# Another operand order for the single 128-row tile at an expert's end

### What is the reference?

```python
def _moe2_ref(x, w_gate, w1, w2):
    logits = x @ w_gate
    expert_idx = np.argmax(logits, axis=1)
    ...
    for e in range(E):
        mask = expert_idx == e
        xe = x[mask]
        h = np.maximum(xe @ w1[e], 0.0)
        ye = h @ w2[e]
        out[mask] = gate_w[mask, None] * ye
```

### What was edited?

A unit with `w` = 1 takes functions of its own on TensorE, ScalarE and VectorE. In the first product the 128 rows (`xT_hi`, `xT_lo`) are stationary and w1 moves in two halves of 512 columns; ScalarE applies the relu into `h_sb`, TensorE transposes each half in four 128x128 blocks into PSUM, and ScalarE and VectorE make the high and low parts of hT from there, in halves. The second product's matmuls are the same ones. VectorE's list for such a unit has both `xT_lo_part(u + 1, ...)` ahead of `route_b_next` and the evictions. Units of 256 rows are as before.

```diff
--- before.py
+++ after.py
@@ -161,6 +161,7 @@
         w_hi.append(sb("w_hi1", [P, WCOL], F32R))
         xT_hi, xT_lo = [sb(f"xT_{n}", [P, KT, 2 * P], F32R) for n in ("hi", "lo")]
         hT_hi, hT_lo = [sb(f"hT_{n}", [P, FT, 2 * P], F32R) for n in ("hi", "lo")]
+        h_sb = sb("h_sb", [P, FF])
 
         def xs_block(t):
             return xs_t[:, t * NQ:(t + 1) * NQ, :].rearrange("p a (k c) -> p k a c", c=Q)
@@ -198,6 +199,7 @@
         ps_rank = bank(5, (RT + 1) * E).rearrange("p (t e) -> p t e", e=E)
 
         ps_H = [bank(1), bank(2), bank(3)]
+        ps_HT = [bank(3), bank(0)]
         ps_Y = [bank(4), bank(5)]
         ps_YT = bank(6)
         ps_L = bank(7, 2 * E).rearrange("p (t e) -> p t e", e=E)
@@ -637,7 +639,35 @@
                     act.wait_ge(s_sent2, u * 32 + 16)
                     a.activation(ys_out[:, :, 0:SC], ys[:, :, 0:SC], ACT.Copy).then_inc(s_ysout, 1)
 
+                def relu(u, half, l=l):
+                    act.wait_ge(s_H[l], u * 4 + (2 * half + 1))
+                    a.activation(h_sb[:, half * BANK:(half + 1) * BANK], ps_H[half], ACT.Relu).then_inc(s_HThi[l], 1)
+
+                def hT_hi_half(u, half, l=l):
+                    act.wait_ge(s_H[l], u * 4 + (2 * half + 2))
+                    w = FT // 2
+                    a.activation(hT_hi[:, half * w:(half + 1) * w, 0:P],
+                                 ps_HT[half].rearrange("p (f t) -> p f t", t=P), ACT.Copy).then_inc(s_HThi[l], 1)
+
+                def single(par, pair, u, l=l):
+                    relu(u, 0)
+                    if l == 0:
+                        yT_copy(u, 0)
+                    hT_hi_half(u, 0)
+                    if l == 0:
+                        yT_copy(u, 1)
+                    relu(u, 1)
+                    if l == 0:
+                        send_copy(u)
+                    hT_hi_half(u, 1)
+                    if l == 0:
+                        route_exp(u)
+                    xT_hi_part(u + 1, 0)
+                    xT_hi_part(u + 1, 1)
+
                 def unit(w, par, pair, u, j, u0, l=l):
+                    if w == 1:
+                        return single(par, pair, u)
                     hT_hi_part(u, 0, w)
                     if l == 0:
                         yT_copy(u, 0)
@@ -955,7 +985,32 @@
                     else:
                         v_.memset(away[:, 2:3], 0.0).then_inc(s_ys[l], 1)
 
+                def hT_lo_half(u, half, l=l):
+                    dve.wait_ge(s_HThi[l], u * 4 + (2 * half + 2))
+                    fs = slice(half * FT // 2, (half + 1) * FT // 2)
+                    v_.tensor_tensor(hT_lo[:, fs, 0:P], ps_HT[half].rearrange("p (f t) -> p f t", t=P),
+                                     hT_hi[:, fs, 0:P], ALU.subtract).then_inc(s_HTlo[l], 2)
+
+                def single(par, pair, u, l=l):
+                    hT_lo_half(u, 0)
+                    if l == 0:
+                        take_logits(u)
+                        choose_next(u)
+                    hT_lo_half(u, 1)
+                    rows_T(u + 1, 0)
+                    rows_T(u + 1, 1)
+                    xT_lo_part(u + 1, 0)
+                    xT_lo_part(u + 1, 1)
+                    if l == 0:
+                        route_b_next(u)
+                    evict(u, 0, 1)
+                    evict(u, 1, 1)
+                    dve.wait_ge(s_ys[l], u * 2 + 4)
+                    take_meta(u + 1)
+
                 def unit(w, par, pair, u, j, u0, l=l):
+                    if w == 1:
+                        return single(par, pair, u)
                     hT_lo_part(u, 0, w)
                     hT_lo_part(u, 1, w)
                     split_next(w, l, par, pair, j, 0)
@@ -1185,7 +1240,61 @@
 
                     wait_alone(pe, s_wlo, pair * (2 * PIECES) + (l * E + par + 1) * PIECES)
 
+                def first_of_single(u, half, par, ks, l=l):
+
+                    hi, lo = w1_of(w_hi[par]), w1_of(w_lo[par])
+                    cols = slice(half * BANK, (half + 1) * BANK)
+                    if half == 0:
+                        pe.wait_ge(s_Tlo[l], u * 2 + 2)
+                    for k in ks:
+                        t_.matmul(ps_H[half], xT_hi[:, k, 0:P], hi[:, k, cols], start=(k == 0), stop=False)
+                        t_.matmul(ps_H[half], xT_hi[:, k, 0:P], lo[:, k, cols], start=False, stop=False)
+                        last = t_.matmul(ps_H[half], xT_lo[:, k, 0:P], hi[:, k, cols], start=False, stop=(k == KT - 1))
+                    if ks[-1] == KT - 1:
+                        last.then_inc(s_H[l], 1)
+
+                def h_T(u, half, l=l):
+                    pe.wait_ge(s_HThi[l], u * 4 + (2 * half + 1))
+                    for f in range(FT // 2):
+                        last = t_.transpose(ps_HT[half][:, f * P:(f + 1) * P],
+                                            h_sb[:, half * BANK + f * P:half * BANK + (f + 1) * P], ident[:, :])
+                    last.then_inc(s_H[l], 1)
+
+                def second_of_single(u, par, fs, l=l):
+
+                    hi, lo = w2_of(w_hi[par]), w2_of(w_lo[par])
+                    if fs[0] == 0:
+                        pe.wait_ge(s_ys[l], u * 2 + 1)
+                    for f in fs:
+                        if f % (FT // 2) == 0:
+                            pe.wait_ge(s_HTlo[l], u * 4 + (2 if f == 0 else 4))
+                        t_.matmul(ps_Y[0], hT_hi[:, f, 0:P], hi[:, f, :], start=(f == 0), stop=False)
+                        t_.matmul(ps_Y[0], hT_hi[:, f, 0:P], lo[:, f, :], start=False, stop=False)
+                        last = t_.matmul(ps_Y[0], hT_lo[:, f, 0:P], hi[:, f, :], start=False, stop=(f == FT - 1))
+                    if fs[-1] == FT - 1:
+                        last.then_inc(s_Y[l], 2)
+
+                def single(par, u, l=l):
+                    first_of_single(u, 0, par, range(KT))
+                    if l == 0:
+                        next_T(u, 0)
+                    first_of_single(u, 1, par, range(KT // 2))
+                    h_T(u, 0)
+                    if l == 0:
+                        next_T(u, 1)
+                    first_of_single(u, 1, par, range(KT // 2, KT))
+                    if l == 0:
+                        next_logits(u)
+                    second_of_single(u, par, range(0, 2))
+                    h_T(u, 1)
+                    second_of_single(u, par, range(2, FT // 2 + 2))
+                    if l == 0:
+                        next_ranks(u)
+                    second_of_single(u, par, range(FT // 2 + 2, FT))
+
                 def unit(w, par, pair, u, j, u0, l=l):
+                    if w == 1:
+                        return single(par, u)
                     first_product(u, 0, w, par)
                     if l == 0:
                         next_T(u, 0)
```

### What does the profiler show before the change?

One profiled execution on the slowest core, in us unless ns is written; L12 is line 12 of the kernel. 1 busy time (PEld: TensorE's weight loads), 2 busy tenths in 40 slices (PEclk: granted clock), 3 DMA queues, 4 the chain that ended last, 5 costly groups with the idle time before them and its releaser, 6 DMA issues.

```text
span 1570.5 us, 29990 instructions
## 1 busy us (share of the span) xinstructions
PE 1469.3 (94%) x10718; PEld 1367.0 (87%) x10719; DVE 833.3 (53%) x1714; ACT 537.1 (34%) x802; POOL 189.6 (12%) x173
## 2 busy tenths in 40 slices
PE   7999999999992999999999999965999999999996
PEld 7999999999991988898989989864988988999995
DVE  5677777676762545636446545433335555334532
ACT  4455445444551414323324324123123233122310
POOL 1001101100135000101011100011101111001100
PEclk9999999999995999999999999986999999999998
DMA  3443324323315123414442323124144134144111
GB/s 99 122 141 90 124 75 133 113 77 126 106 35 213 27 95 94 138 47 143 141 146 81 97 86 90 41 72 157 47 145 149 37 135 149 47 155 148 44 42 40
DMA packets 127926, 159.04 MB, mean 101 GB/s; under 512 B 54284, under 2 KB 101388, under 8 KB 119696
## 3 DMA queue, kind: packets, MB, share of 16 engines
q1 hardware_dynamic: 115984, 125.03, 26.2%
q0 software_dynamic: 11760, 33.25, 5.6%
q10 hardware_dynamic: 144, 0.28, 0.1%
HBM read 120.95 MB, written 43.69 MB: 105 GB/s over the span
## 4 chain that ended last, share of the span: by engine, by line
PE 93%; DVE 2%; DMA 2%; issue 1%; SPq 1%; POOL 0%; ACT 0%; DVEq 0%; POOLq 0%; ACTq 0%
PE ps L1164 11%; PE ps L1166 11%; PE ps L1165 11%; PE ps L1076 10%; PE ps L1178 10%; PE ps L1179 9%; PE ps L1180 9%; PE ps L1046 7%; PE ps L1018 3%; PE ps L1142 2%; PE ps L1019 2%; PE ps L1020 2%; PE ps L1032 2%; PE ps L1135 1%; PE ps L1062 1%
## 5 line engine op out<-in xcount | busy, mean ns | idle before, releaser
L1164 PE MATMUL ps<-xT_hi,w_hi 128*128 128x256 f32 (+1 forms) x1376 | 396.4, 288 | 67.4 <-DVE xT_lo L923 64.6
L1166 PE MATMUL ps<-xT_lo,w_hi 128*128 128x256 f32 (+1 forms) x1376 | 391.0, 284 | 0.0
L1165 PE MATMUL ps<-xT_hi,w_lo 128*128 128x256 f32 (+1 forms) x1376 | 390.8, 284 | 0.0
L1164 PEld LDWEIGHTS ps<-xT_hi,w_hi 128*128 128x128 f32 x1376 | 266.8, 194 | 72.5 <-DVE xT_lo L923 67.3
L625 ACT ACTIVATE hT_hi<-ps 128x512 fp32r<-128x512 f32 (+1 forms) x172 | 97.7, 568 | 649.1 <-PE ps L1166 649.1
L935 DVE SCALAR_TENSOR_TENSOR hT_lo<-ps,hT_hi 128x512 fp32r<-128x512 f32 (+1 forms) x172 | 112.3, 653 | 346.6 <-ACT hT_hi L625 346.6
L1165 PEld LDWEIGHTS ps<-xT_hi,w_lo 128*128 128x128 f32 x1376 | 267.0, 194 | 1.2
L1166 PEld LDWEIGHTS ps<-xT_lo,w_hi 128*128 128x128 f32 x1376 | 266.7, 194 | 0.0
L1178 PE MATMUL ps<-w_hi,hT_hi 128*128 128x512 f32 x640 | 253.3, 396 | 0.0
L1179 PE MATMUL ps<-w_lo,hT_hi 128*128 128x512 f32 x640 | 250.5, 391 | 0.0
L1180 PE MATMUL ps<-w_hi,hT_lo 128*128 128x512 f32 x640 | 250.0, 391 | 0.0
(11 more groups left out here) (156 smaller groups left out, 1887.7 us busy)
## 6 DMA issues: line engine op xcount, KB each, us to landing
w_raw<-w SPq DMA_DIRECT2D x64, 1024.0 KB, 6.7
qk<-qk_in SPq DMA_DIRECT2D x64, 320.0 KB, 3.9
xs<-routed SPq DMA_DIRECT2D x156, 128.0 KB, 3.1
vv<-v_in SPq DMA_DIRECT2D x32, 256.0 KB, 3.2
routed<-nobody_row SPq DMA_DIRECT2D x16, 264.0 KB, 3.6
v_last<-v_last_in SPq DMA_DIRECT2D x32, 64.0 KB, 2.9
xs<-routed SPq DMA_DIRECT2D x24, 64.0 KB, 3.7
out<-ys,id_i POOLq DMA_INDIRECT x46
```

Of the source, the lines that this page charges most:

```text
L1164: t_.matmul(o, hi[:, k, cols], xT_hi[:, k, 0:w * P], start=(k == 0), stop=False)
L1165: t_.matmul(o, lo[:, k, cols], xT_hi[:, k, 0:w * P], start=False, stop=False)
L1166: last = t_.matmul(o, hi[:, k, cols], xT_lo[:, k, 0:w * P], start=False, stop=(k == KT - 1))
```

### What were the times without the change?

| what | value |
|---|---|
| median of 3 runs | 1574.86 us (1572.29 to 1576.04) |
| the profiled execution: its own time | 1572.51 us |
| its span in the trace | 1570.5 us |
| TensorE matmuls, busy | 1469.3 us (94%), 10718 instructions |
| VectorE busy | 833.3 us (53%) |
| ScalarE busy | 537.1 us (34%) |
| GpSimd busy | 189.6 us (12%) |
| mean granted TensorE clock | 0.966 of full speed |
| chain that ended last | PE 93%, DVE 2%, DMA 2% |

### What was predicted before the run?

TensorE was taken to bound both expert layers; each single saves 5.1 - 0.8 + 1.4 = 5.7 us, less 0.4 leaves 5.3, so 32 us for six. That gave 1543 us, range 1533 to 1556 us.

### Faster or slower?

The edit saved 2.7% of the run time.

The changed kernel takes 1531.65 us (median of 4 runs, 1530.65 to 1532.62), against 1573.57 us before on the same chip. The ratio is 0.9733, with a 95% interval of 0.9715 to 0.9750. That is 41.9 us less; the forecast of 1543 us stood 32 us under the kernel before.

A forecast was written before the change was run, and what follows sets the result against it.

The forecast's parts named there:

- 5.1 us for the matmuls: First product of each single: 24 wide matmuls taking 5.5 us replace 96 narrow ones taking 10.6 us, saving 5.1 us.
- 0.8 us for the transposes: Each single: eight added transposes of h cost 0.8 us, reckoned from 0.38 us per four.
- its allowance of 0.4 us: Each single: estimated 0.4 us lost because relu, transpose, high and low part follow each other with few matmuls as cover.
- the prediction's way to a slower kernel: Singles: uncovered ScalarE and VectorE chain, TensorE waits some 3 us per half, run near 1580 us; chance of slower 0.03.
- The pause: End of each single: TensorE's 1.44 us idle nearly all goes with low parts ahead of the eviction, saving 1.4 us.
- the slow stretch: Part of a layer 0 single, 0.41 us per matmul instead of 0.28; moving or growing left to range, no size given.
- 5.3 us for all six: Net saving forecast for each of the six singles: 5.7 us less the estimated 0.4 us.
- 32 us in the forecast: Total saving forecast for the six singles together, at 5.3 us each.

### Why was the prediction right in kind and too small?

**The main cause of the measured outcome.** TensorE bounds the expert layers, and the first product of a single tile (the odd last 128 rows of an expert, a "single" for short) is 24 matmuls with 512 moving columns, 0.23 us apart, instead of 96 with 128 columns, 0.11 us apart. A single tile in the second layer (layer 1) fell from 17.8 us to 12.6 to 13.1 us, which includes a pause of 1.44 us that a new order of VectorE's work removed. The prediction named this cause, and took 5.1 us for the matmuls less 0.8 us for the transposes. With VectorE's old order kept, the change of operands alone took 17.8 to 14.2 us, 3.6 us, or 22 us for six singles; the forecast's terms for it, less its allowance of 0.4 us, give 3.9 us. That kernel as a whole took 30.9 of the 41.9 us, part of them by the clock, as told below.

**The transposes and the chain behind them were sized nearly right.** Two groups of transposes cost 0.35 us each, and another 0.1 us in the matmul behind each: 0.9 us instead of 0.8. In the second layer the two waits for the low parts of the transposed h cost 0.36 us each, 0.7 us instead of the 0.4 us allowed; in the first layer (layer 0) the logits cover one of them. A wait of 3 us at each half, the prediction's way to a slower kernel, did not come: six to twelve matmuls of 512 columns, 1.4 to 2.7 us, covered each step of ScalarE and VectorE almost fully.

**The pause was sized well.** TensorE's 1.44 us pause at the end of each single vanished. With the order of VectorE's work changed alone, a single and the unit behind it became 1.7 us shorter in five of six places: the distance between the two matmuls around the pause fell from 1.83 to 0.23 us, and the matmuls behind it gave another 0.1 us. That kernel took 12.3 us less than the one before, of which the trace puts 8.6 us in these places. So each single gave some 0.3 us more here than the 1.4 us forecast, and the transposes and waits took some 0.4 us more; that the two nearly cancel is luck.

**The step that failed: the slow stretch was left to the range and stood at nothing in the sum.** The prediction saw that part of a single in layer 0 ran its matmuls in 0.41 us instead of 0.28, and left to its range of 1533 to 1556 us whether that stretch moves or grows. That it could vanish had no term. It was a fall of TensorE's clock to half, once in each of the two singles of layer 0. Each cost 3.2 to 3.4 us: 6.8 us at half clock lose half of themselves, and the kernel in which only the moving columns of that product were widened from 128 to 256 ran these two singles at full clock, 2.45 us faster each, in spite of 0.77 us for the wider moves. In the changed kernel's trace both falls are gone, 6.4 to 6.8 us together. That is why layer 0's singles, with the units behind, gave 8.8 us each and layer 1's 5.05 us, where the forecast had 5.3 us for all six; the 0.36 us that the logits cover in layer 0 are in the difference too. Two of layer 1's four gave 5.3 us, and the other two 4.8 to 4.9 us, with a new pause of 0.2 or 0.3 us behind them that no other engine ends. Without the clock's part, the six singles gave 31 us, against 32 us in the forecast.

The Trainium skill says in TensorE: Matmul & The Clock Gate, Part 1, that the clock gate is set "based on how busy the PE has been recently". The trace shows no idle stretch ahead of the fall: TensorE had been busy for all of the 10.5 us before it, with matmuls of 128 moving columns and the logits. With those matmuls widened to 256 columns and the logits kept, the granted clock stayed full, which agrees that what TensorE had just done decides it.

**What the prediction had no term for: a wait for code.** Before, TensorE idled 2.76 us, once, at the start of the fourth unit, with no other engine to wait for; the changed kernel doesn't. With 64 matmuls that never run put at the end of the new list for a single tile, the pause came back with 2.27 us, and the packets of the instruction queue went from 20 back to 22. So the pause hangs on how much code lies in the branch skipped there: with 120 matmuls in it the pause is there, with 56 it isn't, and nothing between was tried. With the matmuls that follow a pause and the next units it was worth 3.2 us. The Trainium skill, Runtime: NRT & Kernel Launch, Instruction fetch mechanics, states the mechanism: "Branching breaks sequential prefetch." The traces agree with it: one packet of instructions was moved within the pause (588.3 to 591 us) in the kernel before, and also within the pause that came back, while the changed kernel moved none from 588 to 595 us, around the start of the same unit.

**The sum.** 37.8 us from the six singles and the units behind them, of which 6.4 to 6.8 us is clock, and 3.2 us from the skipped code, are 41.0 of the 41.1 us between the spans. The missing 10 us of the forecast are those two items.

**What stays open.** The parts aren't independent. With the operands alone the clock still fell in layer 0, behind a pause of 1.83 us, and made the unit after it 1.5 us longer; only with VectorE's order did that go. This is read from one profiled execution of each kernel. Its time was 2.9 us above the median for the kernel with the operands alone, and 1.4 us above it for the one with the logits moved, so the falls seen there may be missing in other executions of them. What sets whether a fall follows a pause is open too. The two halves alone gave 30.9 and 12.3 us, 43.2 together, against 41.9 for both at once; the difference is within the uncertainty of the ratios, so no more is read from it.

### What carries over to other kernels?

When one shape of work has half the moving columns and runs at the same pace per matmul, consider making the small side stationary: here six to twelve wide matmuls per step hid a relu, a transpose and two copies but for 0.36 us at each half. If some matmuls in a row last 1.5 times as long as their neighbours of the same shape, read the granted clock of that stretch, and put its price into the sum with the question whether the change touches what came before it. A branch that is skipped can have a price too: here 2.3 to 2.8 us at one place with 120 matmuls in its body, and none with 56. So shortening a rarely used body can pay on the path that doesn't enter it.

### What did the runs show of the hardware?

- TensorE's clock fell to half while the engine was never idle. In layer 0's singles, matmuls with 128 moving columns started 0.11 us apart, and 1.7 us of logits (8 moving columns in float32) lay among them. The same narrow matmuls without logits (10.6 us, in layer 1, and in layer 0 with the logits moved behind them) kept full clock, as did the logits among matmuls with 256 columns, and the logits between 512-column matmuls in the changed kernel.
- In float32r, a matmul with 128 moving columns started 0.11 us after the one before it, one with 256 columns 0.12 us, one with 512 columns 0.23 us. Doubling 128 to 256 columns cost 0.77 us in 96 matmuls, and was more than paid for by the clock in layer 0.
- A fall can follow a short pause, and need not. Pauses of 1.83 us behind layer 0's new singles were each followed by 3.4 us at half clock; pauses of 1.44 us, in layer 1 and behind layer 0's singles with 256 columns and logits, were not. A pause of 2.28 us at the start of the fourth unit was followed by such a stretch in one trace, and pauses of 2.3 to 2.8 us there in four others were not.
- At the start of the fourth unit, where the body for a single tile is skipped, TensorE idled 2.3 to 2.8 us in every one of the five traces with 120 matmuls in that body, and not at all in the two with 56. No other skip of layer 0 shows a pause of this kind.
